# Attention and two gated MLPs: the opening attention stretch regrouped into slots of two head pairs

**Profile.** One profiled execution on the slowest core, in us unless ns is written; L12 is line 12 of the kernel. 1 busy time (PEld: TensorE's weight loads), 2 busy tenths in 40 slices (PEclk: granted clock), 3 DMA queues, 4 the chain that ended last, 5 costly groups with the idle time before them and its releaser, 6 DMA issues.

```text
span 657.3 us, 9629 instructions
## 1 busy us (share of the span) xinstructions
PE 647.7 (99%) x3206; PEld 519.9 (79%) x3206; DVE 220.3 (34%) x647; ACT 339.1 (52%) x761; POOL 356.6 (54%) x462
## 2 busy tenths in 40 slices
PE   8999999999999999999999999999999999999997
PEld 5577888887887788888888887778888887888886
DVE  3854333344232223343344323322322223111112
ACT  4956655765545544666575565454344445333321
POOL 4765746756536634656664764553355557444420
PEclk9999999999999999999999999999999999999999
DMA  6642332551442233433444333111322243223001
GB/s 227 203 172 94 119 126 92 182 177 52 143 128 70 76 97 129 129 112 112 138 139 157 112 91 119 64 33 65 130 99 98 98 144 138 96 97 96 1 1 64
DMA packets 23248, 72.57 MB, mean 110 GB/s; under 512 B 3328, under 2 KB 4096, under 8 KB 23200
## 3 DMA queue, kind: packets, MB, share of 16 engines
q1 hardware_dynamic: 22656, 71.70, 33.3%
q10 hardware_dynamic: 544, 0.26, 0.1%
HBM read 68.80 MB, written 3.15 MB: 109 GB/s over the span
## 4 chain that ended last, share of the span: by engine, by line
PE 86%; issue 2%; POOL 2%; DVE 2%; ACT 2%; ACTq 0%; DVEq 0%; POOLq 0%
PE ps L994 22%; PE ps L996 22%; PE ps L995 22%; PE ps L1073 4%; PE ps L1075 4%; PE ps L1074 4%; PE ps L978 2%; POOL w_lo L494 2%; PE ps L914 1%; PE ps L901 1%; PE ps L900 1%; PE ps L988 1%; ACT w_hi L560 1%; DVE ps L776 0%; ACT g_hi L593 0%
## 5 line engine op out<-in xcount | busy, mean ns | idle before, releaser
L494 POOL TENSOR_TENSOR w_lo<-w_raw,w_hi 128x256 fp32r<-128x256 f32 (+1 forms) x336 | 277.5, 858 | 250.3 <-ACT w_hi L560 249.8
L994 PE MATMUL ps<-x_hi,w_hi 128*128 128x512 f32 (+2 forms) x485 | 193.9, 400 | 0.0
L996 PE MATMUL ps<-x_hi,w_lo 128*128 128x512 f32 (+2 forms) x485 | 188.9, 389 | 0.0
L995 PE MATMUL ps<-x_lo,w_hi 128*128 128x512 f32 (+2 forms) x485 | 188.5, 389 | 0.0
L560 ACT ACTIVATE w_hi<-w_raw 128x1024 fp32r<-128x1024 f32 (+1 forms) x81 | 101.1, 1248 | 62.7 <-PE ps L996 32.2
L776 DVE SCALAR_TENSOR_TENSOR ps<-squashed,ps 128x512 f32<-128x512 f32 x84 | 58.3, 694 | 203.2 <-PE ps L996 101.6
L996 PEld LDWEIGHTS ps<-x_hi,w_lo 128*128 128x128 f32 x485 | 91.0, 188 | 19.4
L994 PEld LDWEIGHTS ps<-x_hi,w_hi 128*128 128x128 f32 x485 | 91.3, 188 | 18.8 <-issue 0.7
L995 PEld LDWEIGHTS ps<-x_lo,w_hi 128*128 128x128 f32 x485 | 91.4, 188 | 15.0
L593 ACT ACTIVATE g_hi<-ps 128x512 fp32r<-128x512 f32 x84 | 50.2, 598 | 94.3 <-DVE ps L776 94.3
L994 PE MATMUL ps<-g_hi,w_hi 128*128 128x512 f32 x192 | 75.5, 393 | 0.2
(11 more groups left out here) (97 smaller groups left out, 639.1 us busy)
## 6 DMA issues: line engine op xcount, KB each, us to landing
w_raw<-in_w SPq DMA_DIRECT2D x36, 768.0 KB, 4.4
w_raw<-in_w SPq DMA_DIRECT2D x48, 512.0 KB, 3.3
k_raw<-in_k_t SPq DMA_DIRECT2D x36, 128.0 KB, 4.4
q_raw<-in_q_t SPq DMA_DIRECT2D x32, 128.0 KB, 4.3
values<-in_v_t SPq DMA_DIRECT2D x12, 256.0 KB, 4.5
out_x<-out_sb SPq DMA_DIRECT2D x12, 256.0 KB, 2.9
k_window<-in_k_early SPq DMA_DIRECT2D x3, 520.0 KB, 4.5
out_sb<-in_q_early SPq DMA_DIRECT2D x3, 256.0 KB, 3.7
```

Of the source, the lines that this page charges most:

```text
L494: pool.tensor_tensor(w_lo[:, slot, at:at + part], w_raw[:, slot, at:at + part], w_hi[:, slot, at:at + part].bitcast(F32), ALU.subtract).th ...
L994: pe.matmul(ps[:, bank, to], hi, act_hi, start=first, stop=False, skip_group_check=True)
L995: pe.matmul(ps[:, bank, to], hi, act_lo, start=False, stop=False, skip_group_check=True)
L996: return pe.matmul(ps[:, bank, to], lo, act_hi, start=False, stop=last, skip_group_check=True)
```

**Starting point.**

- median of 3 runs: 656.53 us
- profiled execution, own time: 659.0 us
- span of its profile: 657.3 us
- PE busy: 647.7 us (99%)
- ACT busy: 339.1 us (52%)
- DVE busy: 220.3 us (34%)
- first matrix product of the MLPs (PE, L994): starts at 40.3 us

**Task.**

```python
# q, k, v: (2, 8, 768, 64)
scores = q @ k.T / 8
keep = is_sink | in_window           # first 4 keys, or the last 128
a = softmax(where(keep, scores, -1e9))
x = (a @ v) as (1536, 512)
h = x @ w_in; g = h * sigmoid(1.702 * h); x = g @ w_out          # 512 -> 2048 -> 512
out = (sigmoid(x @ w_gate) * (x @ w_val)) @ w_out2               # 512 -> 1536 -> 512
```

**Patch.** The early loop now has slots of two pairs (four heads). The four scores of a slot go into four banks. The transposes of a group of two pairs run one slot behind its scores and the weighing two slots behind, each for two pairs at a time; one PSUM bank instead of two takes the weighed values, and the sink products open its accumulation. The transposed sinks move into spare columns of the first score bank. ScalarE copies the last group's two transposed pairs between the exponentials of the slot's first pair and those of its second, and takes the high part of x at the end of the slot. VectorE first inverts and normalises the second pair of the last slot, then masks the slot's four heads, then inverts and normalises the slot's first pair, then takes the low part of x in the same slot as the high part. The scores of the first two pairs span all 260 key columns over a zeroed window. The idle products go from twelve in the loop to eleven.

```diff
-DIVIDE_LAG, T_LAG_EARLY, W_LAG_EARLY = 1, 2, 3
-EARLY_SLOTS = PAIRS + W_LAG_EARLY
+EARLY_GROUPS = PAIRS // 2
+T_LAG_EARLY, W_LAG_EARLY = 1, 2
+EARLY_SLOTS = EARLY_GROUPS + W_LAG_EARLY
...
+def group_at(slot, lag):
+    return slot - lag if 0 <= slot - lag < EARLY_GROUPS else None
...
-        EARLY_S_BANKS, EARLY_T_BANKS, EARLY_O_BANKS, EARLY_SINK_BANK = [5, 0], [6, 1], [O_BANK, 2], 3
-        EARLY_INVERSE_BANK = 4
-        IDLE_BANK = 2
+        EARLY_S_BANKS, EARLY_T_BANKS = [5, 0, 4, 3], [6, 1]
+        EARLY_SINK_BANK, EARLY_SINK_COLUMNS = EARLY_S_BANKS[0], slice(3 * P, 4 * P)
+        EARLY_INVERSE_BANK = 2
+        IDLE_BANK = O_BANK
         IDLE_COLUMNS = slice(2 * CH, 3 * CH)
         IDLE_AT_START = 5
+        WIDE_PAIRS = 2
 
         def s_bank(u):
-            return EARLY_S_BANKS[u % 2] if u < CHUNK_UNITS else ST_BANK
+            return EARLY_S_BANKS[u % 4] if u < CHUNK_UNITS else ST_BANK
...
-            for m in range(EARLY_SLOTS):
-                if pair_at(m, T_LAG_EARLY) is not None:
-                    copy_pair_transposed(m - T_LAG_EARLY)
-                if m < PAIRS:
-                    exponentiate(2 * m)
-                    exponentiate(2 * m + 1)
-                    guard_pair(m)
-                if group_weighed_in(m) is not None:
-                    x_high(group_weighed_in(m))
+            for slot in range(EARLY_SLOTS):
+                pair, turned = 2 * slot, group_at(slot, T_LAG_EARLY)
+                if slot < EARLY_GROUPS:
+                    exponentiate(2 * pair)
+                    exponentiate(2 * pair + 1)
+                    guard_pair(pair)
+                if turned is not None:
+                    copy_pair_transposed(2 * turned)
+                    copy_pair_transposed(2 * turned + 1)
+                if slot < EARLY_GROUPS:
+                    exponentiate(2 * pair + 2)
+                    exponentiate(2 * pair + 3)
+                    guard_pair(pair + 1)
+                if group_at(slot, W_LAG_EARLY) is not None:
+                    x_high(slot - W_LAG_EARLY)
...
+            dve.memset(k_window[:, 0, 0:WIDE_PAIRS, P:KC], 0.0).then_inc(wide_ready, 1)
...
-            for m in range(EARLY_SLOTS + 1):
-                divided = pair_at(m, DIVIDE_LAG)
-                if m < PAIRS:
-                    if m % PAIRS_PER_TILE == 0:
-                        dve.wait_ge(masks_ready, m // PAIRS_PER_TILE + 1)
-                    dve.wait_ge(scored, 2 * m + 1)
-
-                    wait_from(dve, exponents, 2 * m - 1)
-                    mask_and_max(2 * m)
-                if divided is not None:
-                    invert_pair(divided)
-                if m < PAIRS:
-                    dve.wait_ge(scored, 2 * m + 2)
-                    wait_from(dve, exponents, 2 * m)
-                    mask_and_max(2 * m + 1)
-                if divided is not None:
-                    normalise_pair(divided)
-                if m > 0 and group_weighed_in(m - 1) is not None:
-                    x_low(group_weighed_in(m - 1))
+            for slot in range(EARLY_SLOTS):
+                if group_at(slot, T_LAG_EARLY) is not None:
+                    invert_pair(2 * slot - 1)
+                    normalise_pair(2 * slot - 1)
+                if slot < EARLY_GROUPS:
+                    for u in range(GROUP * slot, GROUP * slot + GROUP):
+                        if u % H == 0:
+                            dve.wait_ge(masks_ready, u // H + 1)
+                        dve.wait_ge(scored, u + 1)
+
+                        wait_from(dve, exponents, u - 1)
+                        mask_and_max(u)
+                    invert_pair(2 * slot)
+                    normalise_pair(2 * slot)
+                if group_at(slot, W_LAG_EARLY) is not None:
+                    x_low(slot - W_LAG_EARLY)
...
+                    pe.wait_ge(wide_ready, 1)
                 elif p == 1 or t > 0 and j == 0:
                     pe.wait_ge(early_loaded[t], 32)
 
-                wait_from(pe, masked, 2 * p)
-                at = keys_of(2 * p)
+                wait_from(pe, masked, 2 * p - 2)
+                if p % 2 == 0:
+                    wait_from(pe, sinks_copied, sink_groups_to(p // 2 - 1))
+                at = slice(0, KC) if p < WIDE_PAIRS else keys_of(2 * p)
                 for odd in range(2):
                     rows = slice(D * odd, D * odd + D)
-                    pe.matmul(ps[:, EARLY_S_BANKS[odd], at], early_queries(t)[rows, P * j:P * j + P],
+                    pe.matmul(ps[:, s_bank(2 * p + odd), at], early_queries(t)[rows, P * j:P * j + P],
                               k_window[rows, t % 2, j, at], start=True, stop=True).then_inc(scored, 1)
...
-                    wait_from(pe, sinks_copied, sink_groups_to(p // 2))
-                    pe.transpose(ps[0:GROUP * NS, EARLY_SINK_BANK, 0:P], probs_sink[:, p // 2 % 2, :], ident[:, :])
+                    pe.wait_ge(masked, min(2 * p + 3, CHUNK_UNITS))
+                    pe.transpose(ps[0:GROUP * NS, EARLY_SINK_BANK, EARLY_SINK_COLUMNS], probs_sink[:, p // 2 % 2, :], ident[:, :])
...
-                if p % 2 == 0:
-
-                    wait_from(pe, x_ready, 2 * (g - 1))
+                if p % 2 == 0 and not sinks_apart(g):
+
+                    wait_from(pe, x_ready, 2 * g)
...
-            for m in range(EARLY_SLOTS):
-                if m < PAIRS:
-                    score_pair(m)
-                if m < W_LAG_EARLY:
-                    keep_clock(2, IDLE_BANK)
-                if pair_at(m, T_LAG_EARLY) is not None:
-                    transpose_pair(m - T_LAG_EARLY)
-                if group_weighed_in(m) is not None and sinks_apart(group_weighed_in(m)):
-                    weigh_early_sinks(group_weighed_in(m))
-                if m < W_LAG_EARLY:
-                    keep_clock(2, IDLE_BANK)
-                if pair_at(m, W_LAG_EARLY) is not None:
-                    weigh_pair(m - W_LAG_EARLY)
-                if m == PAIRS:
+            for slot in range(EARLY_SLOTS):
+                turned, weighed = group_at(slot, T_LAG_EARLY), group_at(slot, W_LAG_EARLY)
+                if slot < EARLY_GROUPS:
+                    score_pair(2 * slot)
+                    if slot == 0:
+                        keep_clock(3, IDLE_BANK)
+                    score_pair(2 * slot + 1)
+                if slot < W_LAG_EARLY:
+                    keep_clock(4, IDLE_BANK)
+                if turned is not None:
+                    transpose_pair(2 * turned)
+                    transpose_pair(2 * turned + 1)
+                if slot == EARLY_GROUPS:
                     pe.wait_ge(masked, CHUNK_UNITS)
                     pe.wait_ge(x_ready, 4 * READY_TILES)
-                if m >= PAIRS:
-                    early_hidden(0, m - PAIRS, whole)
+                    early_hidden(0, 0, whole)
+                if slot >= EARLY_GROUPS:
+                    early_hidden(0, slot - EARLY_GROUPS + 1, whole)
+                if weighed is not None:
+                    if sinks_apart(weighed):
+                        weigh_early_sinks(weighed)
+                    weigh_pair(2 * weighed)
+                    weigh_pair(2 * weighed + 1)
```

More of the change, by code:

```diff
@@ L217, in keys_of @@
             return slice(P, 2 * P if kind_of(u // H) == BATCH_FIRST else KC)
-        def o_bank(g):
-            return EARLY_O_BANKS[g % 2] if g < CHUNK_UNITS // GROUP else O_BANK
         first_pair_loaded = sem("first_pair_loaded")
@@ L231, in build @@
         blanks_ready = sem("blanks_ready")
+        wide_ready = sem("wide_ready")
         ident_ready = sem("ident_ready")
@@ L600, in copy_early_sinks @@
                 wait_from(act, group_summed, sink_groups_to(g - 1))
-                act.activation(pt_sink_whole[0:GROUP * NS, g % 2, :], ps[0:GROUP * NS, EARLY_SINK_BANK, 0:P],
+                act.activation(pt_sink_whole[0:GROUP * NS, g % 2, :], ps[0:GROUP * NS, EARLY_SINK_BANK, EARLY_SINK_COLUMNS],
                                ACT.Copy).then_inc(sinks_copied, 1)
@@ L628, in x_high @@
                     act.wait_ge(weighted, GROUP * (g + 1))
-                act.activation(x_hi[:, pairs, P * t:P * t + P], ps[:, o_bank(g), 0:2 * P].rearrange("r (j s) -> r j s", j=2),
+                act.activation(x_hi[:, pairs, P * t:P * t + P], ps[:, O_BANK, 0:2 * P].rearrange("r (j s) -> r j s", j=2),
                                ACT.Copy).then_inc(x_hi_ready, 2)
@@ L768, in x_low @@
                 dve.wait_ge(x_hi_ready, 2 * (g + 1))
-                dve.tensor_tensor(x_lo[at], ps[:, o_bank(g), 0:2 * P].rearrange("r (j s) -> r j s", j=2), x_hi[at].bitcast(F32),
+                dve.tensor_tensor(x_lo[at], ps[:, O_BANK, 0:2 * P].rearrange("r (j s) -> r j s", j=2), x_hi[at].bitcast(F32),
                                   ALU.subtract).then_inc(x_ready, 2)
@@ L933, in weigh_pair @@
                 (t, j), g = divmod(p, PAIRS_PER_TILE), p // 2
-                o = ps[:, o_bank(g), p % 2 * P:p % 2 * P + P]
+                o = ps[:, O_BANK, p % 2 * P:p % 2 * P + P]
```

(11 more changed lines are left out.)

**Predicted.** Bound taken: a serial ring of in-order VectorE and ScalarE in the early stretch. Six slots 11.3 us, opening some 2, tail perhaps half a microsecond, summed as 656.5 + 13.5 = 670 us, range 664 to 675.

**Effect.** New time over old: 1.0188, so slower.

The changed kernel takes 669.38 us, the median of 3 runs (668.04 to 669.74), against 656.53 us before (656.25 to 658.75). The ratio is 1.0188, with a 95% interval of 1.0165 to 1.0210: slower by 12.85 us in the medians.

A forecast was written before the change was run, and what follows sets the result against it.

The forecast's parts named there:

- Nothing behind the early stretch gives time back: After the first chunk's attention, TensorE is busy to the end, so the early stretch's length enters the time one to one.
- A slot takes one serial turn of 5.9 us: Early loop: VectorE and ScalarE work in series, 6.05 us less about 0.15 overlap, 1.9 above the 4.01 of before.
- Six slots, each 1.9 us longer, make 11.3 us: Early loop, tiles 1 to 3: six two-pair slots, each longer by the serial turn, add 11.3 us.
- The opening loses 2 us: Start of the early loop: fourth pair's exponentials and normalise, 1.37 + 0.68, precede the fifth pair's mask; some 2 us lost, estimated.
- The tail loses half a microsecond: End of the early stretch: weighing two pairs at a time costs perhaps half a microsecond.
- The rival that was named: Early loop: VectorE's work on x fits ScalarE's waits, slightly under 4.01 us, kernel near 655.5 us; chance of faster 0.04.

**Why the prediction was right.**

The main cause: the new order of VectorE's instructions ties it and ScalarE into one serial ring of 5.85 us per two pairs, where before the two overlapped at 4.01. This is shown by putting only VectorE's order right: with the low part of x taken a slot later, and the masks of a slot's first pair put ahead of the previous pair's inversion, the kernel took 657.67 us in place of 669.38, a ratio to before of 1.0005 (0.9989 to 1.0021). Each of the two moves alone came to 663.7 and 663.8 us in one run each. The other parts of the change, all still in, bring nothing measurable together. In the profiled executions the six slots from the fifth pair's first mask to the end of the last normalise are 8.91 us shorter with VectorE's order put right (25.53 for 34.44), the opening 2.30 and the tail 1.32.

Step by step, in the profiled executions:

- *Nothing behind the early stretch gives time back.* Right: the MLP's fourth product group starts 10.33 us later, and the span is 10.3 us longer.
- *A slot takes one serial turn of 5.9 us, summed from the rows of before.* Right: 5.85 us in the later slots, 5.44 to 5.70 in the first three, where tiles are smaller or no sinks are copied yet.
- *Six slots, each 1.9 us longer, make 11.3 us.* The mechanism is right, the term too large. From the fifth pair's first mask to the end of the last normalise, after takes 34.44 us (13.12 to 47.56) and before 25.74 (14.97 to 40.71): 8.70 us. The step took 4.01 us, the steady rate, for the old slot; six old slots with the way of the last pair through the pipeline at their end come to 4.29 each (25.74 / 6), the new ones to 5.74.
- *The opening loses 2 us, because the fourth pair's softmax stands ahead of the fifth pair's mask.* The order does cost about that: with the masks alone put ahead of the inversion and the normalise, the fifth pair's first mask came at 11.45 us and not at 13.12, 1.67 earlier. Yet before had it at 14.97, so by the traces the opening gained 1.85 us. What the step left out is that in before the softmax did not set the pace of these pairs. VectorE waited for scores that stood in TensorE's queue behind idle products (2.10 us for the mask at 7.38, 1.82 for the one at 10.11), and four of these products took 2.07 us. In after the last eight came in fours of 1.20 us. That shortness is not due to the change: in the kernel with further idle products the work up to there is the same, but for an inverse in SBUF that made one normalise on the way 0.27 us longer, and there four products took 2.07 us again and the mask came at 14.83. Most of the gain of 1.85 us thus goes with the execution that was profiled.
- *The tail loses half a microsecond.* This term is too small: it lost 3.48 us (7.47 against 3.99, from the end of the last normalise to the fourth product group). Behind TensorE's gaps the granted clock read 0.50 from 45 to 50 us, and the way from the tail's first transpose to the end of the second product group took 3.08 us (47.61 to 50.69), against 1.77 at full clock in the kernel with VectorE's order put right (36.39 to 38.16): 1.31 us. The remaining 2.17 goes with the regrouping, the tail's length at full clock of 6.15 less 3.99: four pairs still to weigh, and in one output bank, so that the last group waits until the low part of the one before is read out.

The three together are -1.85 + 8.70 + 3.48 = 10.33 us. The forecast put 13.5 for them, though its own terms, 11.3, 2 and 0.5, add up to 13.8. So the way the change acts and the length of the new slot were foreseen, but that 670 us lies so near the median of 669.38 is luck: the tail was 3.0 us above its term, the six slots 2.6 and the opening 3.85 below theirs, and these errors largely cancel. The 2.5 us between 10.33 and the 12.85 of the medians are the distance of the profiled execution of before from its own median (2.47 us). If its faster executions have the shorter idle products, this and the 1.85 us of the opening have one cause; no trace here shows a faster execution of before.

The rival that was named, a ring that stays open because VectorE's work on x fits into ScalarE's waits, is out: from 14 to 50 us ScalarE waited 10.2 us in six waits for the first masks, and VectorE 8.8 us in six waits for the high part. That TensorE's half clock set the slots is out as well: two neighbouring slots of the changed kernel took 5.85 us each, one at a granted clock of 0.71 and one at 1.00, and with further idle products, at 1.00, a slot took 5.90 us and the kernel 670.26. That one output bank instead of two, or the sinks in a score bank, set the slots is out too: both stayed when VectorE's order was put right, and a slot took 4.23 us.

The Trainium skill, "PSUM — Partial Sum Buffer", section "Engine vs sequencer instructions", says that the queues of ScalarE, VectorE and GpSimd are strict FIFO. The trace agrees: a mask whose scores were done at 39.60 us started at 41.62, behind a low part that had waited 1.60 us.

**What to carry to other kernels.**

When two in-order engines hand work to each other, write down each one's order for one turn of the loop and look for the point where A ends its turn with what B needs and B ends its turn with what A needs next; the turn is then the sum of both and not the larger. Put the consumer of a last-minute result one turn later, and whatever starts the other engine's next turn ahead of the leftovers of this one. Here the ring came with the order and not with the larger slots: these stayed, and with the order put right it was gone. A steady rate read from a trace is not the length of a stretch: the way out of the pipeline belongs to it.

**What the runs showed of the hardware.**

In the opening the granted clock reads 1.00, yet idle products of 512 columns took 0.52 us each in before (four in 2.07 us) and 0.30 each for the last eight of after (four in 1.20). The Trainium skill, "TensorE: Matmul & The Clock Gate", Part 1, says that the array's clock is held at half by default and that activity releases it. The products' lengths agree with that: five at the very start took 2.50 us in both kernels. The column of the granted clock does not show it.

In the kernel with further idle products the inverse lay in SBUF in place of PSUM, so that both inputs of the normalise came from SBUF. There nine of twelve normalises of 128x512 took 0.68 or 0.69 us, and the other three 1.16, 1.26 and 1.59:

```profile
...
22.82 1.28 POOL L470 TENSOR_TENSOR k_lo<-k_raw,k_hi 128x512 fp32r<-128x512 f32 x1
...
23.05 1.59 DVE L764 TENSOR_TENSOR probs_n<-probs,inverse 128x512 f32<-128x512 f32 x1
...
32.43 0.68 DVE L764 TENSOR_TENSOR probs_n<-probs,inverse 128x512 f32<-128x512 f32 x1
32.57 1.67 POOL L473 TENSOR_TENSOR k_lo<-k_raw,k_hi 128x512 fp32r<-128x512 f32 x1
...
```

The long normalise began during a subtraction of GpSimd from SBUF, which kept its 1.28 us. At 32.43 the normalise began first: it kept its 0.68 us, and the subtraction took 1.67. With the inverse in PSUM the twelve normalises of this size took 0.68 us on average, beside the same work of GpSimd. The Trainium skill, "SBUF — State Buffer", section "Who interferes with whom", says that a VectorE instruction with two SBUF inputs contends with a GpSimd instruction that reads SBUF. The trace agrees, and the engine that began later paid in both places; no run changed the place of the inverse alone.
